# Sink-window attention and two feed-forward layers on one core: the order of dense work around the transposes, the start, the last copies, and a weight operand's place

## The chip, the cores and the metric

The kernel runs on one core of one Trainium2 chip. The metric is the device time of one execution in microseconds; several executions are taken, and their median counts. One further execution is recorded by the hardware profiler, and all rows below are of that one.

## The reference

Two sequences of 768 tokens, 8 heads of 64 channels. Each query sees the first 4 keys (the sinks) and the last 128 keys up to itself:

```
scores = (q @ k.T) / 8                       # per head, 768 x 768
keep   = (key < 4) | (0 <= query - key < 128)
a      = softmax(where(keep, scores, -1e9))
x      = (a @ v) as 1536 tokens x 512
h = x @ w1_in  (512 x 2048);  g = max(0.01 h, h);  x = g @ w1_out  (2048 x 512)
h = x @ w2_in  (512 x 2048);  g = h * sigmoid(h);  y = g @ w2_out  (2048 x 512)
```

All is float32. The dense layers split each operand into a rounded high part and a low remainder (type fp32r) and add three products of 128x128 weights by moving data: high by high, high by low, low by high.

## The kernel before, in words

**Units of work.** Attention goes by 12 tiles of 128 tokens and pairs of heads: 48 pairs (4 to a tile) and 24 halves of a tile (2 pairs each). Every engine runs the same loop over ticks a (LAST = 52). In tick a TensorE writes the scores of heads 2a and 2a+1 (L1205), transposes the probabilities of pair a-1 (turn_pair, L1227) and, in every odd tick, the sink probabilities (and in early ticks the inverse sums) of half (a-3)/2 (turn_half, L1242), and multiplies that half by its values and sink values (weigh_half, L1289). Ticks 0 to 18 (a < FS = 19) are attention alone, with fill-in products on a zero tile (fill, L1173) in ticks 0 to 3. From tick 19 on each tick also carries one of the 48 steps F = a - 19 of layer one: hidden(F+1) is 12 products of 512 columns in two halves of 6 (L1296), project(F) likewise (L1316).

**Order in a tick from 20 on** (L1422 to L1455): scores(2a), six of hidden, turn_half, six of hidden, scores(2a+1), six of project, turn_pair, weigh_half, six of project. Steps at the end of a block of 512 tokens have an order of their own. TensorE runs its instructions strictly as written, so one that waits holds all behind it.

**Banks.** From the job number N_EARLY (L148, 25 here) on, both kinds of transposes share one PSUM bank, t_ps (t_bank, L241); each waits until the one before has been copied out (taken, L1217). A pair's transposes are copied out by ScalarE (take_pair, L691) or, for tiles joined (L128: tile 5 and tiles 8 to 11), by VectorE (part_pair, L885), a half's by VectorE (take_half, L899). Jobs below N_EARLY alternate between t_ps and y_ps[2].

**VectorE in a tick** (L1081 to L1125): the inverse of pair a-1, mask_max(2a) with its join (L867, L880), take_half, scale_half, mask_max(2a+1) with its join, the low part of a w_out tile (low_wout, L968), the low part of g (low_g, L976), part_pair, the low part of a w_in tile (low_win, L960). ScalarE: exp(2a), take_hidden (L716: two passes over h), exp(2a+1), high_wout, high_win. GpSimd scales probabilities, gathers sink columns, splits x, q and k. Weights of layer one come in a tile per tick, by the lists win_in and wout_in (L107 to L119): F = -1 to 12 and 18 to 27 for w_in, F = 1 to 14 and 19 to 28 for w_out, as far as attention reaches.

**Start.** The sync engine issues the first q and k tiles, v and weights (L453 to L473). ScalarE issues eight small loads of the sink values first (L788 to L791), then its first exp, ahead of which an activation table is loaded.

**Layer two** (L1336 to L1391) works in 24 pairs q of 256 hidden channels by blocks b of 512 tokens (q = 8b + i), with seven products in place of eight, made from sums of sub-blocks. The sums of weights of odd q lie in w7_odd, those of even q in w7_even_high and w7_even_low; those of x lie in xs_even for b = 0 and 2 and in xs_odd for b = 1. w7_odd lies right behind xs_even (L223), where stage lies before it is used. At the end of a block the four banks of y are copied out by ScalarE (d = 0, 2; store_half, L780) and VectorE (d = 1, 3; L1042), on semaphores that are raised after d = 1 and d = 3 (L1390), and stored in the order 0 to 3 (L447).

Of the kernel before, what the change touches and what calls it, by code (L numbers as in the profile page):

```python
# [12 lines left out]
P = 128  # L13
# [4 lines left out]
def sink_window_attention_two_ffn(  # L18
# [129 lines left out]
    N_EARLY = job["pair", FS - 2]  # L148
# [3 lines left out]
    with ExitStack() as ctx:  # L152
        def sb(name, shape, dt):
            return ctx.enter_context(nc.sbuf_tensor(name, shape, dt))
# [44 lines left out]
        filler = sb("filler", [P, 2 * P], BF16)  # L199
        att_end = nc.sbuf_base  # L200
# [4 lines left out]
        def over(at, *tensors):  # L205
# [16 lines left out]
        (stage,), _ = over(att_at + 4 * 14 * BLK, ("stage", [2, 2, 2, 2 * P], F32))  # L222
        (xs_even, w7_odd, w_sums, x_sums, w7_even_high), end = over(  # L223
            att_at, ("xs_even", [7, 2, BLK], F32R), ("w7_odd", [2, 7, 2 * P], F32R), ("w_sums", [2, 5, 2 * P], F32),
            ("x_sums", [2, 2 * P], F32), ("w7_even_high", [7, 2 * P], F32R))
        assert end <= att_end, (end, att_end)
# [100 lines left out]
        y_half = sem("y_half")  # L327
        h_taken = sem("h_taken")
# [59 lines left out]
        def _(sp):  # L388
# [67 lines left out]
            load_v(1)  # L456
            load_plain(2)
# [201 lines left out]
        def _(act):  # L659
# [120 lines left out]
            def store_half(q, half):  # L780
                if q < 0 or q % FP != FP - 1:
                    return
                b, d = q // FP, 2 * half
                act.wait_ge((y_half, y_done)[half], NSTEP + q + 1)
                wait(act, out_stored[d], 16 * b)
                nc.scalar.activation(out_sb[:, d, :], y_ps[d][:, :], ACT.Copy).then_inc(out_act, 1)

            for b in range(B):  # L788
                for r in range(REP):
                    n = H * NS  # L790
                    act.dma_start(vs_raw[r * n:(r + 1) * n, b, :], vsink[b]).then_inc(vs_loaded, 16)  # L791
# [74 lines left out]
        def _(dve):  # L866
# [214 lines left out]
            for a in range(LAST):  # L1081
# [11 lines left out]
                if 3 <= a < 3 + 5 + B:  # L1093
                    stack_sink_values(a - 3)
# [8 lines left out]
                if a == FS:  # L1103
                    low_g(0)
# [15 lines left out]
                for s in win_in.get(F, ()):  # L1120
                    low_win(s)
# [46 lines left out]
        def _(pe):  # L1168
# [204 lines left out]
            def project_pair(q, diagonal):  # L1373
# [4 lines left out]
                for d in range(TB):  # L1378

                    s, at = ((0, 3), (0, 3), (1, 2), (1, 2))[d] if diagonal else ((1, 1), (1, 1), (0, 0), (0, 0))[d]  # L1380
                    if first:
                        if b == 0:
                            pe.wait_ge((y_act, y_dve)[d % 2], 2 * (NB - 1) + d // 2 + 1)
                        else:
                            pe.wait_ge((out_act, out_dve)[d % 2], 2 * (b - 1) + d // 2 + 1)
                    slot = split_slot[N_ONE + 2 * q + s]
                    for wp, gp in PASSES:
                        ins = mm(y_ps[d][:, :], g2[:, q % 2, gp, at, d % 2 * P:(d % 2 + 1) * P], wout[:, slot, wp, :],  # L1388
                                 start=(first and wp == HI and gp == HI), stop=(last and wp == LO))
                    if diagonal and d % 2:  # L1390
                        ins.then_inc((y_half, y_done)[d // 2], 1)  # L1391

            for a in range(LAST):
                F = a - FS
                if a < FS:
# [11 lines left out]
                    if a < 4:  # L1407
                        fill((8, 3, 2, 1)[a])
# [16 lines left out]
                if not turns(F) and not turned:  # L1425
                    hidden(F + 1, 0)
                if a in half_job_in:
                    turn_half(half_job_in[a])
                if not turns(F) and not turned:
                    hidden(F + 1, 1)  # L1430
# [15 lines left out]
                if not turns(F):  # L1446
                    project(F, 0)
                if a <= NPAIR:
                    turn_pair(a - 1)
                if a in turned_in:  # L1450
                    weigh_half(turned_in[a])
                project(F, 1)
# [72 lines left out]
```

## Time and profile before

| | us |
|---|---|
| median of 3 runs | 608.27 (608.21 to 610.04) |
| the profiled execution | 608.35 |
| its span, first to last instruction | 606.6 |
| TensorE matmul busy | 599.6 |
| VectorE busy | 365.1 |
| ScalarE busy | 304.9 |
| GpSimd busy | 143.0 |

The span leaves 1.75 us of the profiled execution outside. PE is TensorE's matmul, PEld its weight load, DVE VectorE, ACT ScalarE, POOL GpSimd, SP the sync engine; a q behind a name is the engine's queue of issued transfers. The granted TensorE clock is 0.999 over the span.

### The profile page before, as it was taken

To read this page: it belongs to the slowest core of one execution; us is meant where nothing else is said; L and a number is where in the kernel's file an instruction comes from. 1 tells how busy PE (TensorE), PEld (TensorE's weight loads), DVE (VectorE), ACT (ScalarE), POOL (GpSimd) and SP (SyncE) were. 2 spreads that over 40 slices of the span, in tenths; PEclk is the share of its full clock that TensorE was granted. 3 is DMA by queue.
4 is the path that set the end of the run, shared out by engine and by line. 5 is a ranking of instruction groups with operands and counts; after the bars stand their busy time and mean duration, and the time that the engine had idled before them with its cause. 6 is when DMAs were issued, how large, how long until landed. Compare 5 with 4: busy or idle time off the path is not lost.

```text
span 606.6 us, 10167 instructions
## 1 busy us (share of the span) xinstructions
PE 599.6 (99%) x3568; PEld 508.0 (84%) x3568; DVE 365.1 (60%) x808; ACT 304.9 (50%) x665; POOL 143.0 (24%) x194
## 2 busy tenths in 40 slices
PE   9999999999999999999999999999999999999997
PEld 5778888888788888888888889899998989899995
DVE  4864653545556667422785476767677775756562
ACT  5775555654436453223444564646464554635442
POOL 5934353343444251150475000000000000000000
PEclk9999999999999999999999999999999999999999
DMA  8623543525123223120786534443535544445301
GB/s 299 190 78 87 176 131 98 158 100 162 37 53 106 88 69 95 46 112 2 255 290 228 213 116 138 137 149 123 165 121 174 165 147 135 147 139 196 118 1 69
DMA packets 26961, 80.58 MB, mean 133 GB/s; under 512 B 3360, under 2 KB 4512, under 8 KB 26912
## 3 DMA queue, kind: packets, MB, share of 16 engines
q1 hardware_dynamic: 26528, 79.88, 40.7%
q8 instruction: 29, 0.48, 0.3%
q14 instruction: 20, 0.16, 0.1%
q10 hardware_dynamic: 384, 0.07, 0.1%
HBM read 71.54 MB, written 8.39 MB: 132 GB/s over the span
## 4 chain that ended last, share of the span: by engine, by line
PE 95%; DVE 2%; issue 1%; ACTq 1%; ACT 1%; DVEq 0%
PE y_ps L1331 22%; PE y_ps L1388 22%; PE h_ps L1310 18%; PE s_ps L1339 8%; PE h_ps L1339 8%; PE s_ps L1310 4%; PE o_ps L1272 3%; PE t_ps L1339 3%; PE s_ps L1214 2%; PE t_ps L1239 2%; PE o_ps L1285 1%; ACTq L791 1%; DVE sm L876 1%; PE s_ps L1200 0%; PE y_ps L1200 0%
## 5 line engine op out<-in xcount | busy, mean ns | idle before, releaser
L1331 PE MATMUL y_ps<-g,wout 128*128 128x512 f32 x576 | 146.7, 396 | 0.0
L1388 PE MATMUL y_ps<-wout,g 128*128 128x512 f32 x576 | 139.7, 391 | 0.0
L1388 PEld LDWEIGHTS y_ps<-wout,g 128*128 128x128 f32 x576 | 104.8, 188 | 20.4 <-issue 0.4
L1331 PEld LDWEIGHTS y_ps<-g,wout 128*128 128x128 f32 x576 | 104.0, 188 | 19.7 <-issue 0.7
L1310 PE MATMUL h_ps<-x,win 128*128 128x512 f32 x480 | 118.5, 394 | 0.0
L1310 PEld LDWEIGHTS h_ps<-x,win 128*128 128x128 f32 x480 | 87.3, 188 | 17.4
L973 DVE TENSOR_TENSOR wout<-w_raw,wout 128x512 fp32r<-128x512 f32 x82 | 57.6, 703 | 46.0 <-ACT wout L713 46.0
L674 ACT ACTIVATE prob<-sm,neg_max 128x260 f32<-128x260 f32 (+2 forms) x96 | 42.8, 446 | 75.3 <-DVE sm L882 54.1
L776 ACT ACTIVATE g_f<-c_sum 128x512 f32<-128x512 f32 x24 | 15.2, 633 | 83.4 <-DVE c_sum L1031 83.4
L876 DVE CUSTOM_DVE_ANT_0 sm<-s_ps,mask 128x260 f32<-128x260 f32 (+1 forms) x67 | 27.3, 408 | 49.0 <-PE s_ps L1214 43.9
L978 DVE TENSOR_TENSOR g<-g_f,g 128x512 fp32r<-128x512 f32 x48 | 36.4, 758 | 33.5 <-ACT g L721 33.4
L719 ACT ACTIVATE g_f<-h_ps 128x512 f32<-128x512 f32 x40 | 23.9, 597 | 56.2 <-PE h_ps L1310 55.8
L713 ACT ACTIVATE wout<-w_raw 128x512 fp32r<-128x512 f32 x82 | 48.5, 620 | 0.0
L517 POOL TENSOR_TENSOR prob<-prob,row_inv 128x264 f32<-128x264 f32 (+2 forms) x28 | 19.2, 687 | 106.4 <-DVE row_inv L945 106.4
L1038 DVE TENSOR_TENSOR g<-g_f,g 128x512 fp32r<-128x512 f32 x48 | 33.0, 687 | 17.6 <-ACT g L765 16.4
L1339 PE MATMUL s_ps<-xs_even,w_odd 128*128 128x256 f32 x288 | 38.3, 282 | 0.0
L1339 PEld LDWEIGHTS s_ps<-xs_even,w_odd 128*128 128x128 f32 x288 | 37.2, 191 | 1.2
L1339 PE MATMUL h_ps<-xs_even,w_even_high 128*128 128x256 f32 x192 | 35.2, 282 | 0.0
L1339 PEld LDWEIGHTS h_ps<-xs_even,w_even_high 128*128 128x128 f32 x192 | 30.3, 188 | 1.6 <-DVE e_sum L1025 0.3
L1339 PE MATMUL h_ps<-xs_even,w_even_low 128*128 128x256 f32 x96 | 27.1, 282 | 0.0
L965 DVE TENSOR_TENSOR win<-w_raw,win 128x512 fp32r<-128x512 f32 x34 | 24.8, 729 | 1.1 <-ACT win L705 1.1
L1031 DVE TENSOR_TENSOR c_sum<-s_ps,e_sum 128x512 f32<-128x512 f32 x12 | 8.3, 692 | 28.4 <-PE s_ps L1339 28.4
(150 smaller groups left out, 953.8 us busy)
## 6 DMA issues: line engine op xcount, KB each, us to landing
w_sums<-w_sums SPq DMA_DIRECT2D x32, 640.0 KB, 3.9
w_raw<-w SPq DMA_DIRECT2D x36, 512.0 KB, 3.4
w_raw<-w SPq DMA_DIRECT2D x48, 384.0 KB, 3.0
qk_raw<-qk SPq DMA_DIRECT2D x28, 260.0 KB, 4.4
stage<-w SPq DMA_DIRECT2D x8, 512.0 KB, 5.7
v<-vt SPq DMA_DIRECT2D x12, 256.0 KB, 5.2
y<-qk_raw SPq DMA_DIRECT2D x12, 256.0 KB, 3.1
qk_plain<-qk_first SPq DMA_DIRECT2D x4, 520.0 KB, 4.9
```

The source lines that it names most:

```text
L674: nc.scalar.activation(prob[:, n % PR, 0:W], sm[:, n % 2, 0:W], ACT.Exp, scale=-1.0, bias=neg_max[:, n % 4:n % 4 + 1], accum_out=row_sum[: ...
L713: nc.scalar.activation(wout[:, split_slot[j], 0, :], w_raw[:, j % RING, HD:2 * HD], ACT.Copy).then_inc(wout_high, 1)
L719: nc.scalar.activation(g_f32[:, F % 2, :], h_bank(F)[:, :], ACT.Prelu, alpha=0.01)
L876: nc.vector.tensor_tensor_reduce(out=sm[:, n % 2, 0:W], in0=s_bank(n)[:, 0:W], in1=mask[:, v, 0:W], scale=-SCALE, scalar=START_MIN, op0=AL ...
L965: nc.vector.tensor_tensor(win[:, slot, 1, :], w_raw[:, j % RING, 0:HD], win[:, slot, 0, :].bitcast(F32), ALU.subtract).then_inc(win_ready, 1)
L973: nc.vector.tensor_tensor(wout[:, slot, 1, :], w_raw[:, j % RING, HD:2 * HD], wout[:, slot, 0, :].bitcast(F32), ALU.subtract).then_inc(wou ...
L978: nc.vector.tensor_tensor(g[:, 1, F % 2, :], g_f32[:, F % 2, :], g[:, 0, F % 2, :].bitcast(F32), ALU.subtract).then_inc(g_ready, 1)
L1038: nc.vector.tensor_tensor(g2[:, q % 2, 1, part, :], g_f32[:, half, :].rearrange("p (i n) -> p i n", i=2), g2[:, q % 2, 0, part, :].bitcast ...
L1310: ins = mm(h_bank(F)[:, :], win[:, split_slot[split_of[F]], wp, c * P:(c + 1) * P], x[:, xp, c, tokens(F)], start=(c == 0 and wp == HI and ...
L1331: ins = mm(y_ps[d][:, :], wout[:, split_slot[split_of[F]], wp, d * P:(d + 1) * P], g[:, gp, F % 2, :], start=(first and wp == HI and gp == ...
L1339: ins = mm(to, w_part(q, w_i, 1, wp)[:, 0, c * P:(c + 1) * P], x_part(q // FP, x_i, xp)[:, c, :], start=start and c == 0 and wp == HI and ...
L1388: ins = mm(y_ps[d][:, :], g2[:, q % 2, gp, at, d % 2 * P:(d % 2 + 1) * P], wout[:, slot, wp, :], start=(first and wp == HI and gp == HI), ...
```

## The change

It does the following. (1) N_EARLY grows by one. (2) In ticks from 20 on the two halves of hidden stand together behind turn_half, and the two halves of project stand together behind turn_pair and weigh_half; ticks at a block's end keep their order. (3) The fill of tick 0 has 2 products in place of 8. (4) The eight loads of the sink values are issued by the sync engine, behind v's second tile; ScalarE begins with an Exp of one column of the zero tile into a new tensor, unread, that nobody reads; the pieces of stack_sink_values run one tick later each. (5) In tick 19 VectorE makes low_win of the tile listed for F = -1 ahead of low_g(0), no longer at the end of tick 18. (6) ScalarE's copies of y wait for semaphores raised after d = 0 and d = 2. (7) w7_odd lies last, with stage over it; w_sums, x_sums and w7_even_high move down by its size.

```diff
--- before.py
+++ after.py
@@ -145,7 +145,7 @@
         if 1 <= a <= NPAIR:
             job["pair", a - 1] = len(job)
 
-    N_EARLY = job["pair", FS - 2]
+    N_EARLY = job["pair", FS - 2] + 1
     E_EARLY = 2 * TB
     S_FOUR, S_TWO = 2 * FS - 2, 2 * FS + 2
 
@@ -197,6 +197,7 @@
         pT = sb("pT", [P, 4, 512], F32)
         psT = sb("psT", [P, P], F32R)
         filler = sb("filler", [P, 2 * P], BF16)
+        unread = sb("unread", [P, 1], F32)
         att_end = nc.sbuf_base
 
 
@@ -219,10 +220,11 @@
         assert end <= one_at
         (xs_odd,), end = over(one_at, ("xs_odd", [7, 2, BLK], F32R))
         assert end <= one_end
-        (stage,), _ = over(att_at + 4 * 14 * BLK, ("stage", [2, 2, 2, 2 * P], F32))
-        (xs_even, w7_odd, w_sums, x_sums, w7_even_high), end = over(
-            att_at, ("xs_even", [7, 2, BLK], F32R), ("w7_odd", [2, 7, 2 * P], F32R), ("w_sums", [2, 5, 2 * P], F32),
+        (xs_even, w_sums, x_sums, w7_even_high), end = over(
+            att_at, ("xs_even", [7, 2, BLK], F32R), ("w_sums", [2, 5, 2 * P], F32),
             ("x_sums", [2, 2 * P], F32), ("w7_even_high", [7, 2 * P], F32R))
+        (stage,), _ = over(end, ("stage", [2, 2, 2, 2 * P], F32))
+        (w7_odd,), end = over(end, ("w7_odd", [2, 7, 2 * P], F32R))
         assert end <= att_end, (end, att_end)
         out_sb = qk_raw[:, :, :, :].rearrange("p a b c -> p (a b c)")[:, 0:TB * HD].rearrange(
             "p (t d) -> p t d", t=TB)
@@ -325,6 +327,7 @@
         x_high, x_ready = sem("x_high"), sem("x_ready")
         h_done, y_done = sem("h_done"), sem("y_done")
         y_half = sem("y_half")
+        y_first, y_third = sem("y_first"), sem("y_third")
         h_taken = sem("h_taken")
         g_ready = sem("g_ready")
         y_act, y_dve = sem("y_act"), sem("y_dve")
@@ -454,6 +457,10 @@
             load_v(0)
             load_plain(1)
             load_v(1)
+            for b in range(B):
+                for r in range(REP):
+                    n = H * NS
+                    sp.dma_start(vs_raw[r * n:(r + 1) * n, b, :], vsink[b]).then_inc(vs_loaded, 16)
             load_plain(2)
             for a in range(LAST):
                 T, j = divmod(a, PAIRS)
@@ -781,14 +788,13 @@
                 if q < 0 or q % FP != FP - 1:
                     return
                 b, d = q // FP, 2 * half
-                act.wait_ge((y_half, y_done)[half], NSTEP + q + 1)
+                act.wait_ge((y_first, y_third)[half], b + 1)
                 wait(act, out_stored[d], 16 * b)
                 nc.scalar.activation(out_sb[:, d, :], y_ps[d][:, :], ACT.Copy).then_inc(out_act, 1)
 
-            for b in range(B):
-                for r in range(REP):
-                    n = H * NS
-                    act.dma_start(vs_raw[r * n:(r + 1) * n, b, :], vsink[b]).then_inc(vs_loaded, 16)
+
+            act.wait_ge(filler_ready, 1)
+            nc.scalar.activation(unread[:, :], filler[:, 0:1], ACT.Exp)
             for a in range(LAST):
                 head = a < FS
                 F = a - FS
@@ -1090,8 +1096,8 @@
                     invert_sums(inverted_in[a])
                 if 2 * AHEAD < a <= NPAIR:
                     invert_pair(a - 1)
-                if 3 <= a < 3 + 5 + B:
-                    stack_sink_values(a - 3)
+                if 4 <= a < 4 + 5 + B:
+                    stack_sink_values(a - 4)
                 if FS < a < NPAIR:
                     mask_max(2 * a)
                     if joined(a // PAIRS):
@@ -1101,6 +1107,8 @@
                 if a in scaled_in and a != FS - 1:
                     scale_half(scaled_in[a])
                 if a == FS:
+                    for s in win_in.get(-1, ()):
+                        low_win(s)
                     low_g(0)
                 if not head:
                     if not turns(F - 1):
@@ -1117,7 +1125,7 @@
                     low_g(F + 1)
                 if 1 <= a <= NPAIR and joined((a - 1) // PAIRS):
                     part_pair(a - 1)
-                for s in win_in.get(F, ()):
+                for s in win_in.get(F, ()) if F != -1 else ():
                     low_win(s)
                 if not head:
                     evacuate(F, 0)
@@ -1389,6 +1397,8 @@
                                  start=(first and wp == HI and gp == HI), stop=(last and wp == LO))
                     if diagonal and d % 2:
                         ins.then_inc((y_half, y_done)[d // 2], 1)
+                    elif last:
+                        ins.then_inc((y_first, y_third)[d // 2], 1)
 
             for a in range(LAST):
                 F = a - FS
@@ -1405,7 +1415,7 @@
                     if a in turned_in:
                         weigh_half(turned_in[a])
                     if a < 4:
-                        fill((8, 3, 2, 1)[a])
+                        fill((2, 3, 2, 1)[a])
                     continue
                 if a == FS:
                     hidden(0, 0)
@@ -1422,11 +1432,10 @@
                 if a < NPAIR:
                     scores(2 * a)
                 turned = turns(F - 1)
-                if not turns(F) and not turned:
-                    hidden(F + 1, 0)
                 if a in half_job_in:
                     turn_half(half_job_in[a])
                 if not turns(F) and not turned:
+                    hidden(F + 1, 0)
                     hidden(F + 1, 1)
                 if turns(F):
                     project(F, 0)
@@ -1443,12 +1452,12 @@
                     project(F, 0)
                     project(F, 1)
                     continue
-                if not turns(F):
-                    project(F, 0)
                 if a <= NPAIR:
                     turn_pair(a - 1)
                 if a in turned_in:
                     weigh_half(turned_in[a])
+                if not turns(F):
+                    project(F, 0)
                 project(F, 1)
                 if turns(F):
                     hidden(F + 1, 0)
```

## Rows read from the trace of the kernel before

**Rows 1.** The page, busy time by engine: us (share) x instructions.

```profile
PE 599.6 (99%) x3568; PEld 508.0 (84%) x3568; DVE 365.1 (60%) x808; ACT 304.9 (50%) x665; POOL 143.0 (24%) x194
```

**Rows 2.** Timeline, ticks 40 and 41: start, us, engine line op out<-in xcount [idle before <-releaser].

```profile
195.40 0.40 PE L1214 MATMUL s_ps<-k_hl,q_st 128*128 128x260 f32 x2
...
196.31 0.54 DVE L882 TENSOR_TENSOR sm<-sm 128x128 f32<-128x128 f32 x1
...
197.29 0.62 ACT L713 ACTIVATE wout<-w_raw 128x512 fp32r<-128x512 f32 x1
...
197.94 0.71 DVE L973 TENSOR_TENSOR wout<-w_raw,wout 128x512 fp32r<-128x512 f32 x1 [1.09 <-ACT wout L713]
...
198.58 0.68 DVE L978 TENSOR_TENSOR g<-g_f,g 128x512 fp32r<-128x512 f32 x1
198.63 0.41 PE L1214 MATMUL s_ps<-k_hl,q_st 128*128 128x260 f32 x2
...
198.88 1.56 PE L1310 MATMUL h_ps<-x,win 128*128 128x512 f32 x6
...
199.18 0.68 DVE L893 TENSOR_TENSOR pT<-t_ps,own_or_former 128x512 f32<-128x512 f32 x1
...
200.28 0.27 PE L1254 MATMUL t_ps<-ident,prob_sink 128*128 128x128 f32 x1
```

**Rows 3.** Timeline, part_pair and turn_half of other ticks: 23, 47, and 37.

```profile
73.39 0.68 DVE L893 TENSOR_TENSOR pT<-t_ps,own_or_former 128x512 f32<-128x512 f32 x1
...
74.74 0.27 PE L1254 MATMUL t_ps<-ident,prob_sink 128*128 128x128 f32 x1
...
240.93 0.68 DVE L893 TENSOR_TENSOR pT<-t_ps,own_or_former 128x512 f32<-128x512 f32 x1
...
242.28 0.27 PE L1254 MATMUL t_ps<-ident,prob_sink 128*128 128x128 f32 x1
...
169.43 0.69 DVE L893 TENSOR_TENSOR pT<-t_ps,own_or_former 128x512 f32<-128x512 f32 x1
...
172.27 0.27 PE L1254 MATMUL t_ps<-ident,prob_sink 128*128 128x128 f32 x1
```

**Rows 4.** The chain that ended last, in order of time: start, us, what.

```profile
264.12 2.72 PE s_ps L1310 x12
...
93.61 1.43 PE y_ps L1331 x6
...
373.15 2.72 PE y_ps L1388 x12
...
383.63 2.76 PE y_ps L1388 x12
```

**Rows 5.** Timeline of the start.

```profile
0.80 4.34 ACTq L791 DMA_DIRECT2D vs_raw<-vsink  x8
...
4.78 0.08 DVE L876 DVE_READ_ACCUMULATOR2_ANT neg_max<- 128x1 f32 x1
...
4.80 1.90 PE L1176 MATMUL y_ps<-filler 128*128 128x512 bf16 x8
...
5.23 1.28 ACT L674 ACT_TABLE_LOAD   x1 [5.23 <-issue]
...
6.53 0.40 ACT L674 ACTIVATE prob<-sm,neg_max 128x128 f32<-128x128 f32 x1
...
7.46 0.44 PE L1239 MATMUL t_ps<-ident,prob 128*128 128x128 f32 x2 [0.33 <-ACT prob L674]
```

**Rows 6.** Timeline of tick 19.

```profile
42.64 0.57 ACT L696 ACTIVATE pT<-t_ps 128x512 f32<-128x512 f32 x1
...
43.27 0.20 PEld L1250 LDWEIGHTS t_ps<-ident,inv_wide 128*128 128x128 f32 x2 [0.70 <-ACT pT L696]
```

**Rows 7.** Timeline of the end.

```profile
602.79 0.69 DVE L1048 COPY qk_raw<-y_ps 128x512 f32<-128x512 f32 x1 [0.69 <-PE y_ps L1388]
603.41 0.82 SPq L451 DMA_DIRECT2D y<-qk_raw  x2
```

## The prediction

> **What bounds the kernel.** I read the page first: TensorE is busy for 599.6 us of 606.6, every other engine for 60% or less [rows 1]. So time can be won only where TensorE's stream gets shorter or a gap in it closes, and any wait put in front of a TensorE instruction is paid in full. I then read the chain of waits in order of time, for the length of the dense groups [rows 4], and the timeline of all engines, for what each transposition waits for and how long before it that is ready [rows 2, 3, 5, 6, 7]. Sums are made against the profiled execution, 608.35 us; the median of the runs shown, 608.27, lies 0.08 below. A measurement of this kernel can tell about 0.3%, 1.8 us, from no change.
>
> **The dense products run whole.** Two things follow in each tick from 20 on that keeps the common order.
>
> First, fewer breaks. A dozen in a run takes 2.72 us, six behind another kind of product 1.43 [rows 4]; six behind scores take 1.40 from the first start to the transposition's (198.88 to 200.28) [rows 2]. A split dozen costs 1.40 + 1.43 = 2.83, a joined one behind a transposition 1.43 plus six more at 1.36 to 1.40, so 2.79 to 2.83. Some 40 dozens are joined (project in all of about 27 ticks, hidden in the odd ones). At 0 to 0.04 each that is 0 to 1.6; if the whole difference of 2 x 1.43 and 2.72, 0.14, went, 5.6. I take 0.6, since the extra of a six is mostly its first product behind the transposition, which stays.
>
> Second, turn_half stands 1.40 us earlier, straight behind scores(2a), with no six of hidden ahead of it. Its bank t_ps must have been emptied by part_pair of the tick before. That is not tied to TensorE's new order: it is the end of a chain on the vector side, from scores(2a-1) at 195.40 through the join (to 196.85), ScalarE's exp and its wout (197.29 to 197.91), VectorE's wout (197.94), g (198.58) and pT (199.18 to 199.86) [rows 2]. hidden(F+1) of the even tick, which g also needs, stays where it is. From scores(2a-1) to the next scores(2a), TensorE has the same products in either order, 3.23 us (195.40 to 198.63). So turn_half now asks for the bank at about 198.88, and gets it at 199.86: a wait of 1.0, with hidden(F+1) and all else behind it on TensorE. Before, it came 0.42 after the bank was free [rows 2].
> The same holds in seven odd ticks, 23, 25, 39, 41, 43, 45 and 47. The margins there are 0.67, 0.61, 0.67, 0.42, 0.67, 0.40 and 0.66 (first and last: 74.74 - 74.07, 242.28 - 241.61 [rows 3]; the fourth [rows 2]), 4.10 together. Seven advances of 1.40 less 4.10 are 5.7. A transposition that does wait starts 0.06 after the copy's end (43.21 to 43.27 [rows 6]): 0.4 more. **Cost 6.1.** It recurs, as the vector side hangs on scores(2a-1) of each even tick and carries no debt from the odd one. The bounds: 5 (a stall lets TensorE's queue catch up) to 7.
> Not stalled: tick 37, where no weight is split in the tick before and the margin is 2.15 [rows 3]; 49 likewise; 21, where ScalarE empties the bank just in time; 35, whose order stays; tiles 6 and 7, which have no half's transpositions. turn_pair comes 1.4 earlier too, but in even ticks nothing of what it waits for is late by the trace (its bank was emptied before the tick began); in odd ticks the way from turn_half to turn_pair is as long as before. The sinks' product sees the same distance. g is wanted later by project. Nothing there.
>
> **Start.** ScalarE's eight issues end at 5.14, then comes the table, 1.28, then the first exp at 6.53; its input is ready at 4.86 [rows 5]. After the change table and issues are out of the way, and exp can start at about 4.93, 1.6 earlier. The first transposition, which waited for it at 7.46, comes at about 5.9. Fill of eight took 1.90 [rows 5]; two leave about 0.5, so scores of heads 4 and 5 stand ready before it. From there ticks 0 to 18 are TensorE's own work, which moves as a whole. **Gain 1.55**, bounds 0.5 (the small loads on the sync engine hold q, k and weights back by 3.4 us of issuing) to 1.9. The loads issued before them are enough to keep the transfers running while they are issued, so I expect no loss; the stack pieces, a tick later, still come ahead of tick 11, where they are first wanted.
> Of the table the Trainium skill (ScalarE: Activation LUTs, What ACT_TABLE_LOAD costs) says that a switch costs 1.28 us and a drain of about 1.38 besides. The first exp starts 0.02 after the load's end [rows 5], so the trace shows no such drain here; with it, the sum below would be 1.4 lower, 609.8.
>
> **Tick 19.** turn_half(8) waits 0.70 for ScalarE's pT of pair 17 [rows 6]. With N_EARLY one higher that pair lies in y_ps[2], and the wait goes. VectorE's low_win, which stood ahead of the two mask_max, goes behind take_half, so the next transposition's bank is free 0.65 sooner too. low_win then lies in a wait for ScalarE's g, and costs nothing; without that cover, 0.7. Project(0), which now also waits for pair 17, comes 6 us later. **Gain 0.65**, bounds 0 to 0.8.
>
> **End.** The last copy by VectorE ends at 603.48, but its store is issued second of two that take 0.82 from 603.41 [rows 7], so at about 603.79. With d = 2 copied 0.7 earlier, its store is out of the way. **Gain 0.3**, bounds 0 to 0.4. Within the layer TensorE never waited for these copies.
>
> **The place of w7_odd.** Twelve products behind a pair from w7_odd and xs_even take 2.76, behind w7_even 2.72 [rows 4]; with two such groups in each of 8 odd pairs, and about 0.02 on each of 5 groups of the seven products, at most 1.1 us hang on it. But w7_even_high, which two of three products read, moves to about where w7_odd was, and may take the cost over. **Gain 0.2**, bounds -0.5 (a loss) to 1.1.
> The Trainium skill (TensorE: Matmul & The Clock Gate, Step-by-step: what each phase is for) has two independent read ports, so that loading weights takes nothing from the running product. By that the place would be worth 0, the sum 0.2 higher; the 0.04 of the rows speaks against it, if place is its cause.
>
> **Sum.** 608.35 - 0.6 + 6.1 - 1.55 - 0.65 - 0.3 - 0.2 = 611.15; against the median, 611.1.
>
> **The rivals.**
> *A, the stalls as priced:* 611.1, with its bounds 609.3 to 612.9. Chance 0.52.
> *B, faster, by what a break costs:* if each joined dozen saves the full 0.14 us, layer one gives 5.6 in place of 0.6, and the time is 606.1. For it: the sixes are all near 1.43. Against: 1.40 behind scores, and a dozen behind scores is often 2.74 to 2.82 itself. It decides from 0.12 a dozen. Chance 0.12.
> *C, the change makes no new wait:* VectorE's chain would have to end 1 us sooner. Then 605.1. Against: each link of it stands in the rows, with no gap but ScalarE's. Chance 0.10.
> *D, half made good:* the stalls are there, but only near 0.5 each, since the joins overlap with GpSimd otherwise, and the queue runs ahead after each. 608.1. Chance 0.20.
> *E, the start gives nothing,* since plain tiles or weights land late, or TensorE with fewer fill products is granted the lower clock for some us: 612.7. Chance 0.06.
>
> **The numbers.** A and E are slower: 0.58; D is the same: 0.20; B and C are faster: 0.22. The predicted time is A's. The range goes from 605.9, which takes in B, to 612.9, and leaves out C and tails. A's own range is 609.3 to 612.9.
>
> **What would show it.** In ticks 23, 25, 39 to 47 L1254 should follow the end of L893 by 0.06, and TensorE's busy time between 70 and 250 us show gaps of 0.7 to 1.0; the distance from L1254 to L1254 should grow from 14.0 to about 14.7. The first transposition should start near 5.9, the first product of tick 20 near 50.3, 2.2 earlier than before. L1388 behind odd pairs should be 2.72 to 2.76. If L1254 starts straight behind scores with no gap, the forecast is wrong.

## The result, and the profile after

The changed kernel takes 613.83 us (median of 4 runs, 613.68 to 614.47) against 608.33 before (608.21 to 610.04): ratio 1.0084, 95% interval 1.0067 to 1.0101. It is 5.5 us slower; 611.1 was forecast, with 612.9 as the upper end. The profiled execution is 613.84, its span 612.1 (before: 608.35 and 606.6).

The page after, busy time by engine, answers to [rows 1]:

```profile
PE 599.2 (98%) x3562; PEld 509.1 (83%) x3562; DVE 368.2 (60%) x808; ACT 305.3 (50%) x666; POOL 142.4 (23%) x194
```

TensorE is busy 0.4 us less in a span 5.5 us longer, so the loss lies in gaps. The waits of TensorE between 60 and 260 us (line, releaser, us in total, times, longest) name it:

```profile
PE t_ps L1262 <- DVE pT L899: 6.7, 7, 1.4
PE s_ps L1222 <- DVE neg_max L882: 0.5, 1, 0.5
```

The second line stood there before too. The first is new: seven waits of the sinks' transposition (now L1262) for VectorE's copy (now L899), as forecast. This view leaves out the time in which the last score product is still marked busy. From the start of that product to the start of the transposition I read 0.91, 1.60, 0.91, 1.72, 0.91, 1.72 and 0.91 us (ticks 23, 25, 39, 41, 43, 45, 47), where two that follow at once are 0.12 apart: 7.8 us in all.

The timeline of ticks 39 to 41, after, answers to [rows 2]:

```profile
188.43 0.40 PE L1222 MATMUL s_ps<-k_hl,q_st 128*128 128x260 f32 x2
...
188.71 1.31 POOL L556 TENSOR_TENSOR k_hl<-qk_raw,k_hl 128x528 fp32r<-128x528 f32 x1
...
189.34 0.83 DVE L888 TENSOR_TENSOR sm<-sm 128x128 f32<-128x128 f32 x1
...
193.10 0.40 PE L1222 MATMUL s_ps<-k_hl,q_st 128*128 128x260 f32 x2
193.86 0.17 DVE L951 RECIPROCAL row_inv<-sum_eps 128x2 f32<-128x2 f32 x1
...
196.08 0.41 PE L1222 MATMUL s_ps<-k_hl,q_st 128*128 128x260 f32 x2
...
196.63 1.29 POOL L552 TENSOR_TENSOR q_st<-qk_raw,q_st 64x512 fp32r<-64x512 f32 x1
...
197.00 1.08 DVE L888 TENSOR_TENSOR sm<-sm 128x128 f32<-128x128 f32 x1
...
198.52 0.62 ACT L720 ACTIVATE wout<-w_raw 128x512 fp32r<-128x512 f32 x1
...
199.16 0.72 DVE L979 TENSOR_TENSOR wout<-w_raw,wout 128x512 fp32r<-128x512 f32 x1 [1.09 <-ACT wout L720]
...
199.31 0.41 PE L1222 MATMUL s_ps<-k_hl,q_st 128*128 128x260 f32 x2
...
199.81 0.68 DVE L984 TENSOR_TENSOR g<-g_f,g 128x512 fp32r<-128x512 f32 x1
...
200.41 0.68 DVE L899 TENSOR_TENSOR pT<-t_ps,own_or_former 128x512 f32<-128x512 f32 x1
...
201.14 0.33 PE L1262 MATMUL t_ps<-ident,prob_sink 128*128 128x128 f32 x1 [1.43 <-DVE pT L899]
```

The same operations before, beside those in [rows 2]:

```profile
187.75 0.40 PE L1214 MATMUL s_ps<-k_hl,q_st 128*128 128x260 f32 x2
...
188.66 0.29 DVE L882 TENSOR_TENSOR sm<-sm 128x128 f32<-128x128 f32 x1
188.86 1.31 POOL L549 TENSOR_TENSOR k_hl<-qk_raw,k_hl 128x528 fp32r<-128x528 f32 x1
...
192.43 0.40 PE L1214 MATMUL s_ps<-k_hl,q_st 128*128 128x260 f32 x2
...
192.63 0.17 DVE L945 RECIPROCAL row_inv<-sum_eps 128x2 f32<-128x2 f32 x1
...
195.42 1.29 POOL L545 TENSOR_TENSOR q_st<-qk_raw,q_st 64x512 fp32r<-64x512 f32 x1
```

This is how four waits came out as priced and three 0.6 longer. In tick 39 the wait holds TensorE 0.8. GpSimd does not hang on TensorE there. It begins its k_hl 0.63 ahead of VectorE's join, where the join used to be 0.20 ahead of GpSimd. Both read SBUF; the join, 0.29 us alone, now takes 0.83 and ends 0.15 after GpSimd's instruction. All of VectorE behind it is 0.5 late: row_inv in tick 40 follows TensorE's scores(2a) by 0.76 in place of 0.20. GpSimd scales the probabilities on row_inv, so its q_st starts 0.55 behind scores(2a-1) in place of 0.02, and the next join falls behind it: 1.08 in place of 0.54. Exp, wout, g and pT follow without slack, and the transposition of tick 41 waits 1.6 us in place of 1.0.

Of that the Trainium skill (SBUF — State Buffer, SBUF: two separate sides) says that VectorE and GpSimd share a pair of ports as an exclusive lock, which an instruction of VectorE with two SBUF inputs needs against one of GpSimd that reads SBUF; the later one blocks until the other has ended. The joins at 189.34 and 197.00 agree: they end 0.15 and 0.16 after GpSimd's instruction.

The kernel before shows the same thing at full size, once, in tick 35, whose order the change keeps:

```profile
157.71 1.29 POOL L545 TENSOR_TENSOR q_st<-qk_raw,q_st 64x512 fp32r<-64x512 f32 x1 [2.42 <-ACT q_st L687]
157.98 1.17 DVE L882 TENSOR_TENSOR sm<-sm 128x128 f32<-128x128 f32 x1
```

That join takes 1.17 and ends 0.15 after GpSimd's.

The start after, answers to [rows 5]:

```profile
0.80 1.28 ACT L797 ACT_TABLE_LOAD   x1 [0.80 <-PEq L1527]
...
2.10 0.20 ACT L797 ACTIVATE unread<-filler 128x1 f32<-128x1 bf16 x1
...
5.08 0.40 ACT L681 ACTIVATE prob<-sm,neg_max 128x128 f32<-128x128 f32 x1 [2.78 <-DVE neg_max L882]
...
5.23 0.60 PE L1184 MATMUL y_ps<-filler 128*128 128x512 bf16 x2
```

The Exp starts 0.02 after the table's load ends, so no drain shows here either. The first exp that is read is 1.45 earlier and waits for its input alone. The first pair's transposition starts at 6.19 in place of 7.46, and the first product of hidden at 39.18 in place of 40.49: 1.31 won between these two traces.

Other executions of the same start win less. In every trace TensorE's very first products stand twice as far apart as later ones, and how long that lasts varies. The three fill products of tick 1, in the trace after and in that of tick19_undone (experiment 11), which starts with the same code:

```profile
6.46 0.81 PE L1184 MATMUL y_ps<-filler 128*128 128x512 bf16 x3
...
7.21 1.49 PE L1185 MATMUL y_ps<-filler 128*128 128x512 bf16 x3
```

They stand 0.215 us apart in the first and 0.43 in the second. By 512 columns each that is 2.4 and 1.2 columns in a nanosecond, the two levels of the clock (an estimate from these spacings); the granted clock in the record reads 1.00 for both. Nine traces have this start. In five of them the slow spacing is over before 7 us and hidden's first product comes at 39.03 to 39.67. In four (ends_only, late_turns, tick19_undone, end_undone) it lasts beyond 8 us, and that product comes at 41.07 to 41.50, later than in the kernel before (40.49) and in order_alone (40.68), which has the old start. What decides on it was not found.

Tick 19, after, answers to [rows 6]:

```profile
41.34 0.57 ACT L703 ACTIVATE pT<-y_ps 128x512 f32<-128x512 f32 x1
41.38 0.20 PEld L1258 LDWEIGHTS t_ps<-ident,inv_wide 128*128 128x128 f32 x2
```

The wait of 0.70 is gone: the transposition's weight load (PEld) starts 0.04 behind the copy's start and no longer waits for its end. Hidden's first product to tick 20's first takes 11.41 in place of 11.97: 0.56 won.

Layer two lasts 254.1 us from its first product to its last in both traces. The chain in an odd and an even pair, after, answers to [rows 4]:

```profile
375.11 2.72 PE y_ps L1396 x12
...
385.53 2.76 PE y_ps L1396 x12
```

The end, after, answers to [rows 7]:

```profile
607.45 2.49 SPq L454 DMA_DIRECT2D y<-qk_raw  x4
...
608.89 0.69 DVE L1054 COPY qk_raw<-y_ps 128x512 f32<-128x512 f32 x1 [0.68 <-PE y_ps L1396]
```

From the last copy's start to the span's end it is 3.2 us in place of 3.8.

One gap was in no step. In tail steps of layer one, once attention has ended, VectorE's low part of g meets GpSimd's sums of weights for layer two (after):

```profile
273.48 1.28 POOL L635 TENSOR_TENSOR w_sums<-stage 128x512 f32<-128x512 f32 x1
...
273.57 1.74 DVE L984 TENSOR_TENSOR g<-g_f,g 128x512 fp32r<-128x512 f32 x1 [3.15 <-ACT g L728]
...
275.41 1.38 PE L1339 MATMUL y_ps<-g,wout 128*128 128x512 f32 x5 [0.28 <-issue]
```

A g takes 0.68 in [rows 2]; this one takes 1.74, and the products on it start 0.44 late.

**The account of +5.5 by the two traces:** start -1.3, tick 19 -0.6, seven waits +7.8, late g +0.4, whole dozens -0.3 (what is left of the distance from tick 20 to layer two), layer two 0.0, end -0.6. The terms add up to 5.4, by rounding.

### The profile page after: what moved, and what is told of

The parts are those of the page before. It is cut to its first block, busy times and chain, and to the rows that moved or that the text cites. A ratio compares the mean times of both kernels' runs of the same rounds, so it can differ in the third digit from the quotient of the medians.

```text
span 612.1 us, 10156 instructions
## 1 busy us (share of the span) xinstructions
PE 599.2 (98%) x3562; PEld 509.1 (83%) x3562; DVE 368.2 (60%) x808; ACT 305.3 (50%) x666; POOL 142.4 (23%) x194
## 4 chain that ended last, share of the span: by engine, by line
PE 93%; DVE 3%; issue 2%; ACT 1%; DMA 1%; ACTq 0%; SPq 0%; DVEq 0%
PE y_ps L1396 22%; PE y_ps L1339 19%; PE h_ps L1318 18%; PE s_ps L1347 8%; PE h_ps L1347 8%; PE s_ps L1318 4%; PE o_ps L1280 3%; PE t_ps L1347 3%; PE s_ps L1222 2%; PE t_ps L1247 2%; PE y_ps L1208 1%; PE o_ps L1293 1%; DVE g L984 1%; PE s_ps L1208 1%; DVE pT L899 1%
## 5 line engine op out<-in xcount | busy, mean ns | idle before, releaser
L1339 PE MATMUL y_ps<-g,wout 128*128 128x512 f32 x576 | 141.9, 395 | 0.3 <-issue 0.3
L1339 PEld LDWEIGHTS y_ps<-g,wout 128*128 128x128 f32 x576 | 105.7, 188 | 22.4 <-issue 1.4
L1222 PEld LDWEIGHTS s_ps<-k_hl,q_st 128*128 128x128 f32 x112 | 21.0, 188 | 4.9 <-issue 0.7
```

The source lines that it names most:

```text
L1222: ins = mm(bank_[:, 0:W], q_st[:, h, :], k_hl[:, part, h, 0:W], start=part == HI, stop=part == LO)
L1339: ins = mm(y_ps[d][:, :], wout[:, split_slot[split_of[F]], wp, d * P:(d + 1) * P], g[:, gp, F % 2, :], start=(first and wp == HI and gp == ...
```

## The experiments

The second column below is the distance from the first product of tick 20 to the first of layer two, where the new order acts: 295.81 before, 303.78 after. Each group ran on one chip, with the kernel before at 608.72 (first four), 609.50 (next four) and 608.77 us (last four). The experiments from the sixth on, swap_w7 and order_alone apart, are edits of part_early, the fastest version.

| run | distance, us | median, us | ratio to before, interval |
|---|---|---|---|
| ends_only | 295.83 | 606.05 | 0.9959 [0.9946, 0.9972] |
| part_early | 295.29 | 605.55 | 0.9951 [0.9939, 0.9964] |
| hidden_split | 295.66 | 606.18 | 0.9953 [0.9937, 0.9970] |
| late_turns | 297.32 | 608.47 | 0.9989 [0.9972, 1.0006] |
| low_by_memset | 301.29 | 612.13 | 1.0050 [1.0027, 1.0074] |
| fill_eight | 296.74 | 607.09 | 0.9962 [0.9947, 0.9978] |
| table_late | 297.36 | 605.88 | 0.9947 [0.9929, 0.9966] |
| swap_w7 | 304.48 | 614.24 | one run |
| order_alone | 305.00 | 617.39 | 1.0144 [1.0128, 1.0159] |
| sinks_on_act | 296.84 | 607.22 | 0.9973 [0.9961, 0.9986] |
| tick19_undone | 297.38 | 606.26 | 0.9967 [0.9947, 0.9986] |
| end_undone | 295.28 | 606.68 | 0.9970 [0.9958, 0.9983] |

**1. Everything but the new order (ends_only).** TensorE's loop as before, the rest as changed:

```diff
+                if not turns(F) and not turned:
+                    hidden(F + 1, 0)
                 if a in half_job_in:
                     turn_half(half_job_in[a])
                 if not turns(F) and not turned:
-                    hidden(F + 1, 0)
                     hidden(F + 1, 1)
...
+                if not turns(F):
+                    project(F, 0)
                 if a <= NPAIR:
                     turn_pair(a - 1)
                 if a in turned_in:
                     weigh_half(turned_in[a])
-                if not turns(F):
-                    project(F, 0)
                 project(F, 1)
```

> The changed kernel with TensorE's order in a tick as before (hidden and project split again), all else kept. Theory 1 (the seven waits of turn_half for its bank are the whole loss, 7.8 us, and whole dozens give back 0.3): 613.8 - 7.8 + 0.3 - 0.4 (one late g behind the layer's attention part) = 605.9, with L1262 starting behind six products of hidden and no wait. Rival (the ends or the weight's place cost something too, hidden beneath): 608 or more.

606.05, and the distance is that of before: the seven waits are gone. The median is 2.7 us below the kernel before, which fits the 2.5 that start, tick 19 and end gave in the account. The profiled execution, 608.00, shows only the last two of them: it is one of those with the late start told of above, and its tick 20 begins at 52.69 (before: 52.46). The ten executions lie at 605.7 to 606.3 and at 607.8 to 608.1.

**2. The new order with pT emptied first (part_early).** The kernel after, with VectorE's part_pair ahead of the low parts in common ticks:

```diff
+                early = not head and not turns(F) and not turns(F - 1)
+                if 1 <= a <= NPAIR and joined((a - 1) // PAIRS) and early:
+                    part_pair(a - 1)
                 for s in wout_in.get(F, ()):
                     low_wout(s)
...
-                if 1 <= a <= NPAIR and joined((a - 1) // PAIRS):
+                if 1 <= a <= NPAIR and joined((a - 1) // PAIRS) and not early:
                     part_pair(a - 1)
```

> The changed kernel, with VectorE's part_pair moved ahead of low_wout and low_g in ticks with layer-one work, so that the bank is empty some 1.4 to 2 us earlier while TensorE's order stays the changed one. Theory 1 (bank wait): the seven gaps before the sink transposition vanish, about 606.0. Rival 2 (the wait is for something else, or moves to g, which now comes 0.7 us later, or to a w_out tile): the gaps shrink by no more than half, or a new gap opens ahead of project, 609 or more.

605.55, the fastest of all. Its waits of TensorE in 60 to 260 us hold no line for the transposition any more. The timeline (part_early, the tick that answers to 40):

```profile
193.64 0.73 DVE L888 TENSOR_TENSOR sm<-sm 128x128 f32<-128x128 f32 x1
194.29 0.68 DVE L899 TENSOR_TENSOR pT<-t_ps,own_or_former 128x512 f32<-128x512 f32 x1
```

The copy now ends 1.0 us ahead of the next scores(2a), at 195.96. So the waits hung on the place of pT in VectorE's queue. The join is still long here (0.73, and 1.07 in the tick before), and costs TensorE nothing. Against ends_only the distance is 0.54 shorter: that is what whole dozens give without waits.

**3. Only hidden split again (hidden_split).** As in the first diff, its upper half.

> The changed kernel with only hidden split again (turn_half between its halves), project whole behind turn_pair and weigh_half. Theory 1: turn_half comes as late as before the change, so no gap: about 606.0, within 0.3 of the kernel with both split. Rival 3 (the move of turn_pair ahead of project makes waits too): above 607.5.

606.18, distance 295.66: the waits come from the place of turn_half alone. Whole projects ask little: ahead of turn_pair there are 0.29 and 0.32 us from start to start in ticks 41 and 45, two waits of 0.2 at most.

**4. Whole dozens, but ahead of the transpositions (late_turns).**

```diff
-                if a in half_job_in:
-                    turn_half(half_job_in[a])
                 if not turns(F) and not turned:
                     hidden(F + 1, 0)
                     hidden(F + 1, 1)
+                if a in half_job_in:
+                    turn_half(half_job_in[a])
...
+                if not turns(F):
+                    project(F, 0)
+                    project(F, 1)
                 if a <= NPAIR:
                     turn_pair(a - 1)
                 if a in turned_in:
                     weigh_half(turned_in[a])
-                if not turns(F):
-                    project(F, 0)
-                project(F, 1)
+                if turns(F):
+                    project(F, 1)
```

> The changed kernel with both dozens whole but ahead of the transpositions: scores, twelve of hidden, turn_half, scores, twelve of project, turn_pair, weigh_half. Theory 1: the bank has over 2 us of margin, so no gap, and a whole dozen saves little: 605.5 to 606.2. Rival (the break is what costs, 0.14 us for each joined dozen): 603 or less. Rival 4 (pairs turned this late hold up VectorE's copies in the next tick): 608 or more.

608.47: the first of these missed, and the last was met in number, not in its reason. The distance is 1.5 longer than in ends_only; the rest of the median fits the start, with half of the executions at 607.1 to 607.7 and half at 609.3 to 610.5. There is no wait for the bank. Scores wait for the mask instead (PE waits, late_turns; one of the three, 0.5, stood there before):

```profile
PE s_ps L1222 <- DVE neg_max L882: 2.0, 3, 0.8
```

The two new ones are in ticks 41 and 45. Ahead of each, VectorE's low part of wout meets GpSimd's k_hl, begun 0.36 before it, and takes twice its 0.71 of [rows 2]:

```profile
198.18 1.51 DVE L979 TENSOR_TENSOR wout<-w_raw,wout 128x512 fp32r<-128x512 f32 x1 [1.72 <-ACT wout L720]
```

The mask of tick 41's first scores then starts 3.55 behind them, in place of 2.05. So here whole dozens have a price on either side of the transpositions, and on this side it comes through GpSimd too. No run changed this overlap by itself.

**5. GpSimd's two subtractions without their reads (low_by_memset).** The kernel after; the low parts of q and k of tiles 4 to 11 are left out and zeros written in their place:

```diff
-                    nc.gpsimd.tensor_tensor(q_low, qk_raw[D:P, c % QR, :, 0:P], q_low.bitcast(F32),
-                                            ALU.subtract).then_inc(q_ready, 1)
+                    nc.gpsimd.memset(q_low.bitcast(F32), 0.0).then_inc(q_ready, 1)
```

(and k_hl likewise)

> The changed kernel with GpSimd's low parts of q and k (low_qk, tiles 4 to 11) written as zeros, so those two instructions read nothing from SBUF; the low parts of q and k are left out of the scores. Theory 1b (in ticks 25, 41 and 45 the chain before the bank is longer because VectorE's join of two SBUF operands waits for GpSimd's reads to end, 1.08 us instead of 0.29 to 0.54 in one tick and 0.83 instead of 0.29 in the tick before): every join takes 0.3 to 0.45, and the gaps of 1.5 to 1.6 before the sink transposition shrink to about 0.8 like the other four, 2.4 us less in all, 611.4. Rival (the alternate gaps are long for a longer load of ScalarE or of weights): they stay at 1.5 or more, 613.8.

The distance falls by 2.5, from 303.78 to 301.29; the median is 612.13 where 611.4 was expected. The joins of ticks 39 and 40, and all waits of TensorE (low_by_memset):

```profile
188.60 0.29 DVE L885 TENSOR_TENSOR sm<-sm 128x128 f32<-128x128 f32 x1
...
196.26 0.29 DVE L885 TENSOR_TENSOR sm<-sm 128x128 f32<-128x128 f32 x1
```

```profile
PE t_ps L1259 <- DVE pT L896: 4.4, 7, 0.7
```

All seven waits are of the short kind: those in ticks 25, 41 and 45 fall from 1.5 to 1.6 us to 0.8, 2.3 together. The late g of 0.4 does not occur in this trace either. So the long waits come from the collision with GpSimd's subtractions, and the waits themselves would stay without it. GpSimd's instruction is also shorter (0.52 us in place of 1.29), so what is shown is that its subtractions cause it, not by which port.

**6. The fill of eight again (fill_eight),** on part_early: `fill((8, 3, 2, 1)[a])`.

> The kernel with part_pair early and the fill of tick 0 back at eight products. Theory: eight take 1.9 us and end at 6.6, 0.8 after the exp that the first transposition waits for, so the first transposition comes about 0.8 later and the time is 606.3. Rival (fewer fill products bring nothing, ScalarE's start is all): no change, 605.5. Rival (fill keeps the granted clock up): faster than 605.5.

607.09, where 606.3 was expected; the intervals of this ratio and part_early's overlap, so the medians alone don't tell. The first exp is at 5.08, as in part_early, yet the first transposition comes at 8.26 (part_early 6.01), right behind the scores that follow the fill, and tick 20 at 52.68, no earlier than before the change (52.46). In this profiled execution the eight took 2.79 us (before: 1.90, [rows 5]):

```profile
5.12 2.79 PE L1187 MATMUL y_ps<-filler 128*128 128x512 bf16 x8
```

The first five of them stand 0.43 apart, the slow spacing told of above, which makes up about 1.0 of the 2.25; the six products more, at 0.215 each, make up the rest. Whether fewer fill products prolong the slow spacing, as rival E had it, stays open: it lasted beyond 8 us in four of eleven traces with a fill of two, and in none of three with a fill of eight, which is too few to tell.

**7. Without the unread Exp (table_late),** on part_early:

```diff
-            act.wait_ge(filler_ready, 1)
-            nc.scalar.activation(unread[:, :], filler[:, 0:1], ACT.Exp)
```

> The kernel with part_pair early, without the Exp of one column at ScalarE's start. Theory: the table's load, 1.28 us, comes in front of the first real exp again, the first transposition is 1.2 us later, 606.7. If a drain came with it, as the Trainium skill (ScalarE: Activation LUTs, What ACT_TABLE_LOAD costs) has it, 2.6 later, 608.1. Rival (the start is bound by the arrival of the first q and k tile): no change, 605.5.

605.88 (part_early 605.55, on another chip), and the first exp that is read starts at 5.08 in both: the same. The table load starts early without help:

```profile
1.17 1.28 ACT L681 ACT_TABLE_LOAD   x1 [1.17 <-DVE row_sum L1083]
```

It only needs nothing ahead of it on ScalarE. What the change won here is the moving of the eight issues; the Exp wins nothing.

**8. The weights of layer two exchanged between odd and even pairs (swap_w7),** on the kernel after: `if q % 2 == 0: return w7_odd[...]`.

> The changed kernel with the two tensors of layer two's weight operands exchanged: even pairs now use w7_odd, odd pairs w7_even_high and w7_even_low. Products of xs_even by w7_odd followed each other at 0.120 us, all others at 0.118, in both kernels, though w7_odd moved. Theory 5 (the pairing of these two tensors): the even pairs now take 0.120 and 2.76 behind them, the odd ones 0.118 and 2.72, same time. Rival 6 (the parity, its bank or its helpers): the odd pairs keep 0.120.

614.24 in one run (the kernel after: 613.83): no difference can be told. The chain (swap_w7):

```profile
375.61 2.76 PE y_ps L1396 x12
...
386.12 2.72 PE y_ps L1396 x12
```

2.76 now stands behind even pairs in the blocks that use xs_even (b = 0 and 2): there it goes with w7_odd as a tensor, wherever it lies. In block 1, with xs_odd, dozens of 2.73, 2.75 and 2.77 stand in all three traces and tell no such difference. Why stays open.

**9. The new order alone (order_alone),** on the kernel before: the first diff, reversed.

> The kernel before with TensorE's new order of ticks from 20 on and nothing else. If the parts add up, the seven waits ahead of the sink transposition and the late g come as in the changed kernel (7.8 + 0.4 us), less 0.5 for the whole dozens: 608.5 + 7.7 = 616.2, and from the first product of tick 20 to layer two 303.8 us against 295.8 before. Rival: some of the waits in the changed kernel belong to the other parts (the later low part of w_in in tick 19, or the changed start, shift GpSimd against VectorE): then the distance is below 302 and the time below 614.5. By the recorded forecast's price of the waits, 6.1 less 0.6, it would be 614.0.

617.39, 1.2 above the expectation. The seven waits are the same (PE waits, order_alone):

```profile
PE t_ps L1254 <- DVE pT L893: 6.7, 7, 1.4
```

So none of them belongs to the change's other parts. The distance is 1.2 longer than in the kernel after. In place of its late g of 0.4, this trace has another that costs 1.4, which is 1.0 of it:

```profile
320.33 1.17 POOL L630 TENSOR_TENSOR w_sums<-stage 128x256 f32<-128x256 f32 x1
320.84 1.21 DVE L978 TENSOR_TENSOR g<-g_f,g 128x512 fp32r<-128x512 f32 x1
...
322.20 1.16 PE L1331 MATMUL y_ps<-g,wout 128*128 128x512 f32 x4 [1.27 <-DVE g L978]
```

Products that follow such a g start 1.0 to 1.7 us after the ones ahead of them, once between 305 and 325 us in this run, in fill_eight, swap_w7 and sinks_on_act, twice in table_late and tick19_undone, and never in the other eight traces. What decides on it was not tried. For this reason, and for that of the start, medians apart by 1 us say little, and the parts are judged by distances in the traces.

**10. The eight loads on ScalarE again (sinks_on_act),** on part_early, ahead of the Exp.

> The version with pT emptied first, but with the eight small loads of the sink values issued by ScalarE again, ahead of its Exp of one column; the fill stays at 2. If it is the moved loads that free the start, the activation table comes behind them again, at about 5.2, the first exp at 6.5 and the first pair's transposition near 7.4 in place of 6.0 to 6.5, and all of tick 20 comes 1.0 to 1.4 later: 606.7. Rival: the start is set by the granted clock and by when the first q and k arrive, and the loads on ScalarE cost nothing: 605.6, with the transposition below 6.6.

607.22. The start (sinks_on_act):

```profile
4.75 1.28 ACT L797 ACT_TABLE_LOAD   x1 [4.75 <-issue]
6.04 0.20 ACT L797 ACTIVATE unread<-filler 128x1 f32<-128x1 bf16 x1
6.15 0.39 ACT L677 ACTIVATE prob<-sm,neg_max 128x128 f32<-128x128 f32 x1
```

The first transposition is at 7.07 and tick 20 at 51.48, 1.05 later than in part_early. That is what moving the eight issues gives, with the fill at two. The rest of the 1.7 us between the medians fits the late g told of above, which this trace has and part_early's has not. Together with fill_eight it shows two bounds side by side: with either one put back the start is over 1 us later, and both had to go.

**11. Tick 19 as before (tick19_undone),** on part_early: N_EARLY without the +1, low_win(-1) at the end of tick 18.

> The version with pT emptied first, but with the bank numbers (N_EARLY) and the place of low_win in tick 19 as before. If this part gives what the trace of the changed kernel shows, the distance from the first product of hidden to the first product of tick 20 goes from 11.4 back to about 12.0 (0.6), and the time is 606.1. Rival: later slack takes it up: the distance is 11.4, 605.6.

Hidden's first product to tick 20's first is 11.98 again (part_early 11.40): the 0.6 is this part's. The median, 606.26, agrees, but start and late g move it by more than 0.6, so it proves nothing.

**12. The copies of y as before (end_undone),** on part_early: `act.wait_ge((y_half, y_done)[half], NSTEP + q + 1)`.

> The version with pT emptied first, but ScalarE's copies of y wait for the semaphores raised after d = 1 and d = 3, as before. If the 0.57 us between the traces at the end come from them, the distance from the last product to the landing of the last store goes from 3.2 back to 3.8, and the time is 606.1. Rival: the difference is only the variation of a transfer (2.06 against 2.35 from issue to landing), and the issue itself gives the forecast's 0.3 or less: 605.8, with a distance of 3.5.

The last copy by VectorE (end_undone, span 606.1), with ScalarE's at the same time again, 602.31:

```profile
602.31 0.69 DVE L1054 COPY qk_raw<-y_ps 128x512 f32<-128x512 f32 x1 [0.69 <-PE y_ps L1399]
```

From there it is 3.8 us to the span's end, against 3.2 in part_early (600.25 to 603.5). From the last product's start to the span's end I read 4.24 to 4.26 us in the three traces with the old waits (before, order_alone, end_undone), and 3.66 to 3.69 in the eleven with the new ones: 0.55 to 0.6, and no variation of a transfer.

## Why the prediction was right in direction and too small

- **Where the new wait stands: right.** The seven ticks, the releaser (L899) and the absence of waits in 21, 35, 37 and 49 are as forecast. ends_only and order_alone show that TensorE's new order makes them, part_early that it does so only with pT last in VectorE's queue.
- **The size of the waits: this is the step that failed.** The term was 6.1 and measured 7.8. The four in ticks 23, 39, 43 and 47 were priced at 0.79 and came at 0.79 (0.91 less 0.12). Those in ticks 25, 41 and 45 were priced 0.85 to 1.06 and came at 1.5 to 1.6: 1.7 us in all. The sentence that failed is that the vector side "carries no debt from the odd one". It carries it through GpSimd: a wait moves TensorE, and with it VectorE's join, against GpSimd's subtractions, and the join's length changed from 0.29 and 0.54 to 0.83 and 1.08. low_by_memset shows it: without the subtractions these three waits are 0.8 too. The row of the join with 0.54 for tick 40 stood in [rows 2]; those of 0.29 in tick 39 and 1.17 in tick 35, for the same shape, would have told that its length hangs on what GpSimd does, and that a shift must be priced with it. Rival D had the overlap of joins and GpSimd, but with the wrong sign.
- **Late g: no term.** +0.4 after, from the same pair of engines.
- **Whole dozens: right in size.** 0.6 forecast; 0.54 in part_early against ends_only, 0.3 left over between before and after. Rival B (5.6) is out. A whole project behind a pair's transposition takes 2.84 in part_early, a split one 1.39 + 1.47 before. In both traces the first product behind a transposition stands 0.31 ahead of the second and others 0.23, and one such first product stays.
- **Start: 1.55 forecast, 1.31 between the two traces;** the issues put back alone cost 1.05. The cause was half right: the issues, and not the Exp ahead (table_late). The fill of two matters as well (fill_eight). That executions with the same start differ by up to 2.5 us had no place in the sum; it is near rival E's second condition, and in four of nine traces it takes the whole gain.
- **Tick 19: 0.65 forecast, 0.56 and 0.58 measured.**
- **End: 0.3 forecast, 0.57 and 0.60 measured.** The forecast counted the issue's turn alone (0.31 after the copy's end before, at once after). The other part is the time from the last store's issue to its landing, 2.33 before and 2.04 after. It repeats: in the three traces with the old waits each store issued 0.4 behind another lands 2.33 to 2.35 after its issue, and the others 2.04 to 2.06. So the store ahead lies in its way; how was only argued.
- **Place of w7_odd: 0.2 forecast, 0.0 measured.** The 0.04 of [rows 4] has nothing to do with place. The rule that was weighed against it (the Trainium skill, TensorE: Matmul & The Clock Gate, Step-by-step: what each phase is for) gave the better answer for the place, though it doesn't explain the 0.04.

- **Slips in the working that change nothing above.** Seven waits of 0.5 make rival D 608.5, not 608.1. The place of w7_odd by its own terms, 8 x (2 x 0.04 + 5 x 0.02), could be worth 1.4, not 1.1. And waits of 0.79 to 1.06 lengthen the distance from L1254 to L1254 from 14.0 to 14.8 to 15.1, not 14.7; from tick 39 on it came at 14.8 and 15.6 in turn.

The differences add up: 1.7 + 0.4 + 0.2 (w7_odd) + 0.2 (start) + 0.1 (tick 19) + 0.3 (dozens) - 0.3 (end) = 2.6, of 2.7 between 611.1 and 613.83.

## What to carry to other kernels

Ahead of moving a consumer earlier on the bounding engine, look where its producer stands in the queue of the other engine; here one move on VectorE, pT ahead of the low parts of wout and g, turns a loss of 5.5 us into a gain of 3, of which 2.5 are start, tick 19 and end. When a stall is priced, the lengths of the instructions that follow are not fixed: look at how the same instruction's length varies over the trace (a join before: 0.29 to 0.56, and once 1.17), find what it overlaps in each case, and shift the two against each other by the stall before summing. A stall of one engine is a shift against every engine that does not wait for it.

## What the runs showed of the hardware

- A join of 128x128 takes 0.29 us alone (tick 39 before) and 1.08 when GpSimd's subtraction of 64x512, 1.29 us long, began 0.37 ahead; it ends 0.15 after that. An instruction of VectorE that came first at 188.66 (before) was not lengthened at all by GpSimd's at 188.86.
- The activation table loads by itself at 1.17 us when nothing is ahead of the first activation on ScalarE, and at 4.75 to 5.23 when eight issues are; an Exp of one column moves it from 1.17 to 0.80, and the first exp that is read starts at 5.08 either way.
- Twelve products behind the sums of w7_odd by xs_even take 2.76, behind the other weights by xs_even 2.72, whatever the place and whatever pair carries them. Not explained.
- The same first products took 0.6 or 1.0 us (fill of two: 0.60 after, 1.04 in tick19_undone and end_undone) at a granted clock of 1.00 in the record. The first transposition varied from 6.01 to 7.37 and hidden's first product from 39.03 to 41.50 over nine traces with one start.
- A store of 256 KB issued 0.4 us behind another lands 2.33 to 2.35 us after its issue; one issued 0.6 or more behind, 2.02 to 2.16 (before, order_alone, end_undone, after, part_early, ends_only).
